# Pooled keys split 112 and 32, one copy of their transposes, and the mixing's hand-overs ahead of the dense chunks

## Chip, cores and metric

The kernel runs on one core of a Trainium2 chip. The metric is the device time of one execution in microseconds, the median of several runs. TensorE (PE) multiplies matrices, VectorE (DVE), ScalarE (ACT) and GpSimd (POOL) work on elements, SyncE (SP) issues the loads and stores.

## What is computed

Two attentions are added and then go through a channel mixing layer and a gated convolution layer. Cut to what matters here:

```python
# q, k, v: [4 batches, 8 heads, 576 tokens, 64]
q_d = q.reshape(B, H, 144, 4, D).mean(axis=3)      # the same for k_d, v_d
out_up = np.repeat(sm_attn(q_d, k_d, v_d), 4, axis=2)       # pooled attention
mask = np.abs(pos[:, None] - pos[None, :]) < 4
out_local = softmax(where(mask, scale * q @ k.T, -1e9)) @ v # local attention
x = out_up + out_local                                      # [4, 576, 512]
h = x.T @ U @ V             # U: 576 x 32, V: 32 x 576, mixes the tokens
u = x + h.T
x = u + relu(u @ w_ch1) @ w_ch2                             # 512 -> 2048 -> 512
h = relu(x @ w_in)                                          # 512 -> 1024
out = (h * sigmoid(conv3(h, conv_w))) @ w_out
```

## The kernel before

Two heads make a pair, 16 pairs in all (NP). The attention part is a software pipeline with one pass per pair and two more at its end: in pass n TensorE makes the local scores of pair n (ten windows of 58 queries against 64 keys, L490 and L496), the local transposes of pair n-2 (L526), the down mixing of pair n-4 (L590, five blocks of tokens, the last with 64 rows), the first half of the up mixing of pair n-5 (L612), the pooled transposes of pair n-2 (L516, in two sets of four), the pooled scores of pair n (L509), the second half of the up mixing, the local output (L553) and the pooled output (L563) of pair n-2, and last the token transposes of pair n-3 (L577). From pass 16 on there are no new pairs, and parts of the dense layer (`hidden`, L480 to L482) stand between these steps.

The other engines' shares of a pass are: VectorE takes the maxima of the local scores (L937), subtracts them (L941, L944), adds the up mixing to x (`add_mix`, L1000), makes the remainder of z (`residual_z`, L993), the pooled maxima (L950), the sums (L955, L960), stores the pair (`store_pair`, L978 and L984), takes reciprocals (L964) and pools q and k of the next pair (L933). ScalarE takes the exponentials (L765 local, L780 pooled) and copies what TensorE left in PSUM: the local transposes (L790), the two sets of pooled transposes (L795, L799), the pooled output (`odt`, L805), the tokens (`xq`, L811) and z (`round_z`, L817). GpSimd normalises both (L402, L394), pools v (L383, L389), and splits the dense weights into two parts (L425, L427), one per pass in `SPLIT_AT`; in pass 2 it also splits the up-mixing weights (`split_mix`, L409 and L412).

The order on each engine is the order in which the code is written; engines wait for each other only through semaphores. PSUM is laid out by hand: the local transposes, the first set and second set of pooled transposes, the up mixing and the token transposes share banks 4 and 5, so that each of them waits for the one before it to be read. For instance the token transposes begin only when VectorE has added the second half of the up mixing:

```python
def tokens(n):
    pe.wait_ge(pair_stored, n + 1)
    pe.wait_ge(pdt1_ready, min(n + 2, NP))
    ...
    elif n >= 2:
        pe.wait_ge(u_stored, 2 * (n - 2) + 2)
```

The local output waits for z's remainder (`zlo_ready`), and the local scores of pair n wait for `lsub_ready` of pair n-1. Loads go out from one queue in the order of the code; q and k, the pooled values (`vg`) and the windows of v (`vw`) have three buffers each.

## Time and profile before

| | |
|---|---|
| median of 3 runs | 738.63 us (738.4 to 741.43) |
| the profiled execution | 738.5 us, its span 736.7 us |
| TensorE busy | 726.0 us of the span |
| VectorE, ScalarE, GpSimd busy | 296.9, 233.3, 178.9 us |
| granted TensorE clock | 1.00 throughout, that is 2.4 GHz |

The times in rows are microseconds from the start of the span. A product's duration in a row runs to its modelled end and overlaps the next one's; the pace is read from one start to the next.

### The profile page before, as it was taken

What the parts mean: (1) busy time and instruction counts of PE and PEld (TensorE: products, weight loads), DVE (VectorE), ACT (ScalarE), POOL (GpSimd) and SP (SyncE); (2) the same over time, 40 slices, a digit from 0 to 9 for tenths busy, and PEclk for the clock granted to TensorE, in tenths of its full rate; (3) what the DMA queues carried; (4) which work ended last, traced back from release to release, by engine and by line L of the source; (5) the groups of instructions that cost most, each with busy time, mean ns of one, the idle gap of its engine ahead of it and who ended that gap; (6) DMA issues with size and microseconds to landing.
All of it is one profiled execution on the core that took longest, in us unless ns stands there. A gap on an engine that the chain in (4) does not pass through costs nothing.

```text
span 736.7 us, 12190 instructions
## 1 busy us (share of the span) xinstructions
PE 726.0 (99%) x4961; PEld 636.0 (86%) x4961; DVE 296.9 (40%) x534; ACT 233.3 (32%) x547; POOL 178.9 (24%) x230
## 2 busy tenths in 40 slices
PE   8899998999999999999999999999999999999998
PEld 4688887888888888888888888888888888888887
DVE  6899993211221112211221113111384665739291
ACT  3666764111111112110210111110173644637271
POOL 7898879970000000000000003434100000000000
PEclk9999999999999999999999999999999999999999
DMA  9766443440000000000000001210000001010101
GB/s 299 251 205 225 172 131 88 136 121 1 1 0 1 1 1 0 1 1 0 1 1 1 0 1 44 57 49 24 0 1 32 22 13 39 1 51 2 52 1 51
DMA packets 16230, 38.28 MB, mean 52 GB/s; under 512 B 1968, under 2 KB 4528, under 8 KB 16176
## 3 DMA queue, kind: packets, MB, share of 16 engines
q1 hardware_dynamic: 16176, 37.51, 16.0%
q8 instruction: 40, 0.66, 0.4%
q14 instruction: 14, 0.11, 0.1%
HBM read 32.78 MB, written 4.72 MB: 51 GB/s over the span
## 4 chain that ended last, share of the span: by engine, by line
PE 95%; POOL 3%; issue 1%; DMA 1%; DVE 0%; ACT 0%; SPq 0%; POOLq 0%
PE ps L480 27%; PE ps L482 27%; PE ps L481 27%; PE ps L590 3%; PE ps L553 2%; PE ps L577 1%; PE ps L563 1%; PE ps L526 1%; PE ps L516 1%; PE ps L496 1%; PE ps L509 1%; PE ps L612 1%; DMA qk<-qk_t 1%; POOL vt L383 1%; POOL pl L394 1%
## 5 line engine op out<-in xcount | busy, mean ns | idle before, releaser
L1013 DVE SCALAR_TENSOR_TENSOR h_lo<-ps,h_hi 128x462 fp32r<-128x462 f32 (+1 forms) x80 | 51.1, 639 | 316.9 <-ACT h_hi L829 316.9
L829 ACT ACTIVATE h_hi<-ps 128x462 fp32r<-128x462 f32 (+1 forms) x80 | 44.5, 557 | 336.7 <-PE ps L482 336.5
L480 PE MATMUL ps<-x_hi,wa_a 128*128 128x462 f32 (+1 forms) x320 | 119.6, 374 | 0.0
L481 PE MATMUL ps<-x_lo,wa_a 128*128 128x462 f32 (+1 forms) x320 | 119.4, 373 | 0.0
L482 PE MATMUL ps<-h_hi,wb 128*128 128x462 f32 (+1 forms) x320 | 119.3, 373 | 0.0
L482 PE MATMUL ps<-x_hi,wa_a 128*128 128x462 f32 (+1 forms) x320 | 119.2, 372 | 0.0
L480 PE MATMUL ps<-h_hi,wb 128*128 128x462 f32 (+1 forms) x320 | 119.1, 372 | 0.0
L481 PE MATMUL ps<-h_lo,wb 128*128 128x462 f32 (+1 forms) x320 | 118.6, 370 | 0.0
L425 POOL CAST wa_a<-stage 128x512 fp32r<-128x512 f32 x16 | 9.8, 612 | 303.4 <-PE ps L482 303.4
L480 PEld LDWEIGHTS ps<-x_hi,wa_a 128*128 128x128 f32 x320 | 60.4, 189 | 7.2
L482 PEld LDWEIGHTS ps<-h_hi,wb 128*128 128x128 f32 x320 | 60.2, 188 | 7.2
L481 PEld LDWEIGHTS ps<-x_lo,wa_a 128*128 128x128 f32 x320 | 60.5, 189 | 6.8
L481 PEld LDWEIGHTS ps<-h_lo,wb 128*128 128x128 f32 x320 | 60.2, 188 | 7.0
L482 PEld LDWEIGHTS ps<-x_hi,wa_a 128*128 128x128 f32 x320 | 60.2, 188 | 6.8
L480 PEld LDWEIGHTS ps<-h_hi,wb 128*128 128x128 f32 x320 | 60.3, 188 | 6.6
L480 PE MATMUL ps<-g_hi,wa_b 128*128 128x462 f32 (+1 forms) x160 | 59.7, 373 | 0.0
L482 PE MATMUL ps<-x_hi,wa_b 128*128 128x462 f32 (+1 forms) x160 | 59.5, 372 | 0.0
L480 PE MATMUL ps<-x_hi,wa_b 128*128 128x462 f32 (+1 forms) x160 | 59.5, 372 | 0.0
L481 PE MATMUL ps<-g_lo,wa_b 128*128 128x462 f32 (+1 forms) x160 | 59.5, 372 | 0.0
L481 PE MATMUL ps<-x_lo,wa_b 128*128 128x462 f32 (+1 forms) x160 | 59.5, 372 | 0.0
L482 PE MATMUL ps<-g_hi,wa_b 128*128 128x462 f32 (+1 forms) x160 | 59.5, 372 | 0.0
L470 POOL COPY hh<-hh 128x2 f32<-128x2 f32 x32 | 6.0, 187 | 136.9 <-ACT hh L878 136.9
(100 smaller groups left out, 1056.2 us busy)
## 6 DMA issues: line engine op xcount, KB each, us to landing
stage<-w_slots SPq DMA_DIRECT2D x48, 256.0 KB, 2.7
qk<-qk_t SPq DMA_DIRECT2D x16, 586.0 KB, 5.9
vw<-v_win SPq DMA_DIRECT2D x16, 320.0 KB, 3.0
vg<-v_grp SPq DMA_DIRECT2D x16, 288.0 KB
out_t<-ostage SPq DMA_DIRECT2D x12, 231.0 KB, 2.1
out_t<-ostage SPq DMA_DIRECT2D x4, 230.5 KB, 2.0
out_t<-ostage SPq DMA_DIRECT2D x4, 230.0 KB, 2.1
um<-u_mix SPq DMA_DIRECT2D x1, 320.0 KB, 10.7
```

Of the source, the lines that this page charges most:

```text
L383: g.tensor_tensor(vt[:], vg[:, r, :, 0:2, :].rearrange("p k f d -> p k (f d)"), vg[:, r, :, 2:4, :].rearrange("p k f d -> p k (f d)"), ALU ...
L394: g.tensor_tensor(probs, probs, rec[:, n % 2, 0:NW].unsqueeze(2).to_broadcast([128, NW, KW]), ALU.mult).then_inc(pl_ready, 1)
L425: g.tensor_copy(slot[:, 0, :], stage[:, n % STAGES, :]).then_inc(hi_split, 1)
L480: t.matmul(dst, w_lo, a_hi, start=start, stop=False)
L481: t.matmul(dst, w_hi, a_lo, start=False, stop=False)
L482: return t.matmul(dst, w_hi, a_hi, start=False, stop=stop)
L496: last = t.matmul(sl[64 * c:64 * c + QB, h, i, :], qk[d, r, 0, FACTOR - 1 + at:FACTOR - 1 + at + QB], qk[d, r, 1, at:at + KW], start=False ...
L509: last = t.matmul(sd[:, h, a, :], qkd[d, n % 2, 0, a * GH:(a + 1) * GH], qkd[d, n % 2, 1, :], start=True, stop=True, skip_group_check=True)
L553: t.matmul(ps[HD * h:HD * h + HD, 6 + i % 2, at:at + QB], vw[keys, r, 2 * i + c, :], plt[keys, n % 2, i, c, :], start=True, stop=True, ski ...
L590: last = t.matmul(z_ps, um[0:rows, blk, :], xq[0:rows, n % 2, blk, :], start=blk == 0, stop=blk == TB - 1, skip_group_check=True)
L829: a.activation(h_hi[:, m % 4, 0:TILES[tile]], h_ps(m, TILES[tile]), ACT.Relu).then_inc(hhi_ready, 1)
L1013: v.scalar_tensor_tensor(h_lo[:, m % 4, 0:w], h_ps(m, w), 0.0, h_hi[:, m % 4, 0:w].bitcast(F32), ALU.max, ALU.subtract).then_inc(hlo_ready, 1)
```

## The change

The 144 pooled keys were cut in two halves of 72. They are now cut in 112 (`KM`) and 32 (`KR`). For the first part there is one product per head and half of the queries over 112 rows; the 32 last keys of the four (head, half) pairs stand below each other, 32 rows each, in one tile of 128 rows. So five transposes replace eight, one copy replaces two, and the pooled output is written as [head, half, 72 queries] in banks 6 and 7. The normalised values go to a tile of their own (`pn`), by two instructions. The pooled values are loaded as 128 rows of 4 x 192 numbers (of each row 64 for the last keys) in place of 72 rows of 2 x 4 x 128.

The down mixing uses all 128 rows in its last block as well (the rows of `um` beyond the tokens hold zeros). The remainder of the up-mixing weights is made by one VectorE instruction over all rows, in pass 4, where GpSimd had two over 32 rows each in pass 2. One weight split leaves pass 3 and comes after the loop. In the first four passes local exponentials stand ahead of the copies, and reciprocals and pooling ahead of the stores; the pooled scores of pair 2 stand ahead of the transposes.

```diff
-SPLIT_AT = (3, 4, 5, 6, 7, 8, 9, 10)
+SPLIT_AT = (4, 5, 6, 7, 8, 9, 10)
 # normalise_pooled (GpSimd)
-                g.tensor_tensor(pd[:, n % RING, :, :], pd[:, n % RING, :, :],
-                                rec[0:GH, (n + 1) % 2, NW:].unsqueeze(2).to_broadcast([GH, 4, GROUPS]),
-                                ALU.mult).then_inc(pd_ready, 1)
+                g.tensor_tensor(pn[:, n % 2, 0:4 * KM].rearrange("p (e k) -> p e k", e=4), pd[:, n % RING, :, 0:KM],
+                                scale.to_broadcast([GH, 4, KM]), ALU.mult)
+                g.tensor_tensor(pn[:, n % 2, 4 * KM:].rearrange("p (e k) -> p e k", e=4), pd[:, n % RING, :, KM:],
+                                scale.to_broadcast([GH, 4, KR]), ALU.mult).then_inc(pd_ready, 1)
 # split_mix (GpSimd); its remainder is residual_vm (VectorE) now
-                for low in (slice(RANK, 2 * RANK), slice(3 * RANK, 4 * RANK)):
-                    g.tensor_tensor(vm4[low, :], vm[low, :], vm4[low, :].bitcast(F32),
-                                    ALU.subtract).then_inc(vm_made, 1)
+                v.scalar_tensor_tensor(vm4[:], vm4[:].bitcast(F32), take[:, 0:1], vm[:], ALU.mult,
+                                       ALU.add).then_inc(vm_made, 1)
 # pooled_transposes (TensorE)
-                        last = t.transpose(pt0[:, k, a * GH:(a + 1) * GH],
-                                           pd[:, n % RING, 2 * h + a, k * GH:(k + 1) * GH], idf[0:GH, 0:GH])
+                for e in range(4):
+                    t.transpose(pt[0:KM, e, :], pn[:, n % 2, KM * e:KM * e + KM], idf[0:GH, 0:GH])
+                t.transpose(pt[:, 4, :], pn[:, n % 2, 4 * KM:], idf[0:GH, 0:GH]).then_inc(pdt_made, 1)
 # pooled_output (TensorE)
-                for k in range(2):
+                for a in range(2):
                     for h in range(2):
                         d = slice(HD * h, HD * h + HD)
-                        last = t.matmul(x_d[d, :], vd[:, r, k, d], pdt[:, n % 2, h, k, :], start=k == 0,
-                                        stop=k == 1, skip_group_check=True)
+                        t.matmul(x_d[d, a, :], vd[0:KM, r, d], pdt[0:KM, n % 2, 2 * h + a, :], start=True,
+                                 stop=False, skip_group_check=True)
+                for a in range(2):
+                    for h in range(2):
+                        keys = slice(KR * (2 * h + a), KR * (2 * h + a) + KR)
+                        last = t.matmul(x_d[HD * h:HD * h + HD, a, :], vd[keys, r, 2 * HD:], pdt[keys, n % 2, 4, :],
+                                        start=False, stop=True, skip_group_check=True)
 # mix_down (TensorE)
-                    last = t.matmul(z_ps, um[0:rows, blk, :], xq[0:rows, n % 2, blk, :],
+                    last = t.matmul(z_ps, um[:, blk, :], xq[:, n % 2, blk, :],
```

The first place is TensorE's program in an even pass (pass 7, say); `ps` is PSUM, `pl` and `pd` (now `pn`) the local and pooled probabilities, `xq` and `um` the tokens and U, `plt` and `pdt` the transposed probabilities, `vw` and `vd` the values. Before:

```order
L526 MATMUL ps<-idf,pl 128x122 x5
L590 MATMUL ps<-xq,um 128x128 x5
L612 MATMUL ps<-vm,z 128x288
L516 MATMUL ps<-idf,pd 72x72 x4
L509 MATMUL ps<-qkd 72x144 x4
L516 MATMUL ps<-idf,pd 72x72 x4
L612 MATMUL ps<-vm,z 128x288
L553 MATMUL ps<-plt,vw 64x58 x20
L563 MATMUL ps<-pdt,vd 64x144 x4
L577 MATMUL ps<-idf,xt 128x128 x4
```

And with the change, on the same engine at the same place:

```order
L524 MATMUL ps<-idf,pl 128x122 x5
L594 MATMUL ps<-xq,um 128x128 x5
L616 MATMUL ps<-vm,z 128x288
L533 MATMUL ps<-idf,pn 112x72 x4
L534 MATMUL ps<-idf,pn 128x72
L514 MATMUL ps<-qkd 72x144 x4
L616 MATMUL ps<-vm,z 128x288
L550 MATMUL ps<-plt,vw 64x58 x20
L561 MATMUL ps<-pdt,vd 64x72 x4
L566 MATMUL ps<-pdt,vd 64x72 x4
L580 MATMUL ps<-idf,xt 128x128 x4
```

The second set of transposes is gone from behind the pooled scores, and the pooled output has become two sets of four.

The second place is VectorE's program in an even pass (`nmaxl` are the local maxima, `xt` is x). Before:

```order
L937 TENSOR_REDUCE nmaxl<-ps 128x10
L941 TENSOR_TENSOR pl<-ps,nmaxl 128x2x3x64
L944 TENSOR_TENSOR pl<-ps,nmaxl 128x2x2x64
L1000 TENSOR_TENSOR xt<-ps,xt 128x288
L993 TENSOR_TENSOR z<-ps,z 64x128
L950 TENSOR_REDUCE ps<-ps 72x2x2
```

With the change, at the same place:

```order
L940 TENSOR_REDUCE nmaxl<-ps 128x10
L1011 TENSOR_TENSOR xt<-ps,xt 128x288
L998 TENSOR_TENSOR z<-ps,z 64x128
L946 TENSOR_TENSOR pl<-ps,nmaxl 128x2x3x64
L949 TENSOR_TENSOR pl<-ps,nmaxl 128x2x2x64
L955 TENSOR_REDUCE ps<-ps 72x2x2
```

The first addition of the mixing and z's remainder now stand between the maxima and their subtraction.

The third place is VectorE's program in pass 17, the last of the loop. Before:

```order
L1000 TENSOR_TENSOR xt<-ps,xt 128x288
L1013 SCALAR_TENSOR_TENSOR h_lo<-ps,h_hi 128x462
L993 TENSOR_TENSOR z<-ps,z 64x128
L1000 TENSOR_TENSOR xt<-ps,xt 128x288
L978 TENSOR_TENSOR xt<-ps,odt 128x232 x2
```

With the change, at the same place:

```order
L1011 TENSOR_TENSOR xt<-ps,xt 128x288
L998 TENSOR_TENSOR z<-ps,z 64x128
L1011 TENSOR_TENSOR xt<-ps,xt 128x288
L1024 SCALAR_TENSOR_TENSOR h_lo<-ps,h_hi 128x462
L983 TENSOR_TENSOR xt<-ps,odt 128x232 x2
```

The remainder of the dense chunk (`h_lo`) has moved behind z's remainder and the second addition. On ScalarE `round_z` likewise stands ahead of the copy of the pooled transposes and of `relu`, and in all passes from 0 on the pooled bias and the first two pooled exponentials now stand ahead of the copy of the pooled output.

## Rows read from the trace of the kernel before

**Rows 1.** The page, the chain that ended last: shares of the span by engine.

```profile
PE 95%; POOL 3%; issue 1%; DMA 1%; DVE 0%; ACT 0%; SPq 0%; POOLq 0%
```

**Rows 2.** Stretch 56 to 64: busy us per engine, granted clock, DMA share, GB/s.

```profile
core 0: us, PE busy (x) PEld busy (x) DVE busy (x) ACT busy (x) POOL busy (x), PEclk, DMA share, GB/s
56.00:64.00 8.00, 8.00 (x160) 6.64 (x149) 7.63 (x16) 5.67 (x24) 7.10 (x7) 1.00 0.67 226
```

**Rows 3.** Timeline of TensorE, one even pass: start, duration, line, operands.

```profile
56.23 0.74 PE L526 MATMUL ps<-idf,pl 122*128 122x122 f32 x5
56.81 1.48 PE L590 MATMUL ps<-xq,um 128*128 128x128 f32 x10
58.22 0.40 PE L612 MATMUL ps<-vm,z 128*128 128x288 f32 x1
58.45 0.41 PE L516 MATMUL ps<-idf,pd 72*72 72x72 f32 x4
58.80 0.71 PE L509 MATMUL ps<-qkd 64*72 64x144 f32 x8
59.44 0.45 PE L516 MATMUL ps<-idf,pd 72*72 72x72 f32 x4
59.69 0.38 PE L612 MATMUL ps<-vm,z 128*128 128x288 f32 x1
60.00 0.91 PE L553 MATMUL ps<-plt,vw 64*64 64x58 f32 x40
60.84 0.71 PE L563 MATMUL ps<-pdt,vd 72*64 72x144 f32 x8
61.48 0.77 PE L577 MATMUL ps<-idf,xt 128*128 128x128 f32 x5
...
63.16 0.32 PE L526 MATMUL ps<-idf,pl 122*128 122x122 f32 x1
```

**Rows 4.** Timeline of TensorE within the same down mixing, single instructions.

```profile
57.60 0.28 PE L590 MATMUL ps<-xq,um 128*128 128x128 f32 x1
57.80 0.37 PE L590 MATMUL ps<-xq,um 64*128 64x128 f32 x1
```

**Rows 5.** Timeline of VectorE in the same pass.

```profile
58.01 0.56 DVE L941 TENSOR_TENSOR pl<-ps,nmaxl 128x384 f32<-128x384 f32 x1
...
58.81 0.45 DVE L1000 TENSOR_TENSOR xt<-ps,xt 128x288 f32<-128x288 f32 x1
59.50 0.30 DVE L993 TENSOR_TENSOR z<-ps,z 64x128 fp32r<-64x128 f32 x1 [0.24 <-ACT z L817]
59.82 0.76 DVE L950 TENSOR_REDUCE ps<-ps 72x4 f32<-72x576 f32 x1
60.62 0.46 DVE L1000 TENSOR_TENSOR xt<-ps,xt 128x288 f32<-128x288 f32 x1
60.99 0.82 DVE L955 TENSOR_REDUCE sums<-pl 128x10 f32<-128x640 f32 x1
```

**Rows 6.** Groups of ScalarE, 49 to 98 us: count, busy us, mean ns.

```profile
L821 ACT CAST x_hi<-xt 128x462 fp32r<-128x462 f32 x4 | 2.3, 566 | 0.0
```

**Rows 7.** The start: GpSimd, TensorE, the load of q and k, DMA share.

```profile
26.61 2.89 POOL L412 TENSOR_TENSOR vm<-vm 32x576 fp32r<-32x576 f32 x2
...
26.20 0.43 PE L490 MATMUL ps<-mask,idb 128*128 128x320 bf16 x2
...
30.77 0.44 PE L516 MATMUL ps<-idf,pd 72*72 72x72 f32 x4 [1.44 <-POOL pd L402]
...
L282 SPq DMA_DIRECT2D qk<-qk_t x1: 375/375/375, 12.8 to 12.8; - x1
...
DMA to landing us min/median/max: 13.0/13.0/13.0
...
16.00:24.00 8.00, 6.06 (x128) 4.48 (x127) 5.23 (x11) 4.89 (x16) 6.23 (x7) 1.00 0.99 325
```

**Rows 8.** The end, pass 16: VectorE and TensorE.

```profile
116.39 0.64 DVE L1013 SCALAR_TENSOR_TENSOR h_lo<-ps,h_hi 128x462 fp32r<-128x462 f32 x1 [1.07 <-ACT h_hi L829]
117.07 0.29 DVE L993 TENSOR_TENSOR z<-ps,z 64x128 fp32r<-64x128 f32 x1
...
117.51 0.91 PE L553 MATMUL ps<-plt,vw 64*64 64x58 f32 x40 [1.30 <-DVE z L993]
```

More of the change, by code:

```diff
@@ L33 @@
 GH = GROUPS // 2
+KR = 32
+KM = GROUPS - KR
 QB = 58
@@ L40 @@
 PAIRS = HEADS // 2
+VC = 2 * HD + HD
 NP = BATCH * PAIRS
@@ L122, in build @@
         biasd = sb("biasd", [GH, 2, 4], stack=att)
-        sb("att_rest", [128, 2544], stack=att)
+        take = sb("take", [128, 1], stack=att)
+        pn = sb("pn", [GH, 2, 4 * KM + 4 * KR], stack=att)
+        sb("att_rest", [128, -2 * 4 * GROUPS + 2543], stack=att)
         xq = sb("xq", [128, 2, TB, 128], stack=att)
@@ L388, in pool_values @@
                     pool.wait_ge(av_ready, n - RING + 1)
-                g.tensor_tensor(vd[:, r, :, :], vt[:, :, 0, :], vt[:, :, 1, :], ALU.add).then_inc(v_pooled, 1)
+                g.tensor_tensor(vd[:, r, :], vt[:, 0, :], vt[:, 1, :], ALU.add).then_inc(v_pooled, 1)
             def normalise_local(n):
@@ L450, in _ @@
             normalise_pooled(NP - 1)
-            for n in range(8, 2 * MC):
+            for n in range(len(SPLIT_AT), 2 * MC):
                 if W_ORDER[n] == ("w2", 8):
-                    pool.wait_ge(pt1_ready, NP)
+                    pool.wait_ge(pdt_made, NP)
                 if W_ORDER[n] in (("w2", 12), ("w1", 8)):
@@ L511, in pooled_scores @@
                 last.then_inc(sd_ready, 1)
-            def pooled_transposes(n, h):
-                for a in range(2):
-                    for k in range(2):
-                        last = t.transpose(pt0[:, k, a * GH:(a + 1) * GH],
-                                           pd[:, n % RING, 2 * h + a, k * GH:(k + 1) * GH], idf[0:GH, 0:GH])
-                return last
             def transposes(n):
@@ L658, in _ @@
                 if n in (1, 2):
-                    keep_busy(6)
+                    keep_busy(6 if n == 1 else 3)
+                if n == 2:
+                    pooled_scores(n)
+                    keep_busy(3)
                 if n == NP:
@@ L670, in _ @@
                 if n >= 2:
-                    first_transposes(n - 2)
-                if n < NP:
+                    pooled_transposes(n - 2)
+                if n < NP and n != 2:
                     pooled_scores(n)
-                else:
+                if n >= NP:
                     hidden(0, n - NP, (KC - 1,))
@@ L791, in copy_transposed, with copy_pooled @@
                        slots[:, 0:NI, :].rearrange("p i (c q) -> p i c q", c=2)[:, :, :, 0:QB]).then_inc(plt_ready, 1)
[L793 to L799 removed]
+            def copy_pooled(n):
+                act.wait_ge(pdt_made, n + 1)
+                if n >= 2:
+                    act.wait_ge(av_ready, n - 1)
+                a.copy(pdt[:, n % 2, :, :], pt).then_inc(pdt_ready, 1)
             def copy_pooled_output(n):
@@ L1017, in _ @@
             v.memset(zeros[:], 0.0).then_inc(zeros_made, 1)
-            v.memset(slots[:, TB - 1, :], 0.0).then_inc(zeros_made, 1)
+            v.memset(ps[:, 5, 0:128 + 5 * GH], 0.0).then_inc(zeros_made, 1)
             v.memset(sums[:, :, :, 0:1], 1.0).then_inc(eps_made, 1)
             v.memset(sums[:, :, :, 1:2], 1e-9).then_inc(eps_made, 1)
+            for c in range(COPIES):
+                v.memset(take[RANK * c:RANK * c + RANK, :], -float(c % 2))
             dve.wait_ge(eps_made, 2)
@@ L1040, in _ @@
                     guarded_sums(n)
+                if n >= NP:
+                    residual_h(0, n - NP)
                 if n == 2:
                     dve.wait_ge(consts_made, 5 + BATCH)
+                if n < 4:
+                    reciprocals(n)
+                    if n + 1 not in EARLY:
+                        pool_qk(n + 1)
+                if n == 4:
+                    residual_vm()
                 if 2 <= n < NP + 2:
                     store_pair(n - 2)
-                if n < NP:
+                if 4 <= n < NP:
                     reciprocals(n)
-                if n + 1 < NP and n + 1 not in EARLY:
-                    pool_qk(n + 1)
+                    if n + 1 < NP:
+                        pool_qk(n + 1)
             residual_h(0, 2)
```

92 lines of the change are left out of this document (43 added, 49 removed).

## The prediction

> **What bounds the kernel now.** I read the chain that ended last first: 95% of it is TensorE and 3% GpSimd [rows 1], so only what shortens TensorE's stream, or a stretch in which TensorE waits, can pay. The dense layers fill the last four fifths of the span and are left as they were. The change lies in the attention passes, before about 140 us, so I went through these in three stretches: a start in which GpSimd and loads are late, ten even passes, and the end, where dense chunks are laid between the last passes.
>
> In an even pass TensorE goes from one start of the local transposes to the next in 6.93 us (56.23 to 63.16) with no gap: each group begins where the one before it stops [rows 3]. VectorE is nearly as full, 7.63 of 8 us [rows 2], with one idle piece of 0.24 us per pass, ahead of z's remainder [rows 5]. So a cut in TensorE's work is worth a few tenths a pass before VectorE, or a loop through both, takes over.
>
> **The last block of the down mixing.** The L590 products start every 0.113 us while blocks are full (56.81 to 57.60 is seven of them), but the two of the 64-row block take 0.20 us, and the two from 57.80 to the up mixing at 58.22 take 0.42 together [rows 3, 4]. A full block should go on at 0.113: ten of them are 1.13 us instead of 1.41, -0.28 a pass. Bounds: 0 (the price lies in the last block whatever its rows) to -0.29.
>
> **Pooled transposes.** Eight of 72x72 took 0.35 and 0.25 us [rows 3]; five with the same 72 columns streamed should take about 0.40, so -0.20, bounds 0 and -0.25. ScalarE's second copy goes, and with it the second hand-over.
>
> **Pooled output.** Four products over 72 rows and 144 columns (eight instructions) took 0.64 us, 60.84 to 61.48 [rows 3]. Now there are four of 112 rows and four of 32 rows, 72 columns each. By columns the first four cost half, 0.32 us. The second four are new: the trace has no 32-row product. From below, the 40 instructions of the local output need 0.84 us, 0.021 each on quarter tiles, so eight could take 0.17. From above, the 64-row block's price of 0.20 each makes 1.6 us. The shapes are nearest to the local output's (narrow, spread over the array), so I take 0.17 plus about 0.3 for the two changes of shape: the whole output 0.80 us, +0.16; ends 0.5 and 2.2 (1.6 with the old 0.64). The Trainium skill, "TensorEngine Tiling (Array Packing)", Key Properties, says that changing the tiling mode drains the engine; the step from full blocks to the 64-row block in rows 4 agrees with it, at about 0.09 us beyond the pace. Going by that rule alone the new output has one more such drain and stays near 0.6 to 0.8 us; the rows' upper end is the harsher.
>
> **The even pass after.** TensorE's own work: 6.93 - 0.28 - 0.20 + 0.16 = 6.61 us. But the edit also puts VectorE's first addition of the mixing and z's remainder ahead of its two subtractions, and this closes a loop: local transposes 0.58, down mixing 1.13, up mixing 0.40 to its end, then on VectorE the addition 0.37 (as 60.62 to 60.99), z's remainder 0.32, the subtractions 0.80 (58.01 to 58.81), the pooled maxima 0.80, the second addition 0.46, a signal back of 0.15 (VectorE's z ends at 117.36, TensorE starts at 117.51), and TensorE's token transposes and next scores, 61.48 to 63.16, 1.68 [rows 3, 5, 8]. The sum is 6.69 us. It beats TensorE's 6.61, so the pass should be 6.7 us, -0.23, and TensorE should be seen waiting before the token transposes, for the second addition, which lets go of their bank.
>
> Not all ten gain. In the four passes in which ScalarE rounds x (0.57 us each, [rows 6]) two exponentials and this rounding now stand ahead of the copy of the pooled output that VectorE's stores wait for. I count these four as no gain (bounds: the -0.23 kept, or +0.2 each). One pass holds VectorE's new 128x576 remainder of the up-mixing weights: the h_lo instruction has the same form and takes 0.64 us for 462 columns [rows 8], so 0.80, of which VectorE's slack hides about 0.3: +0.5. Middle: 6 x -0.23 + 0.5, about -0.9.
>
> **The start.** GpSimd's two quarter subtractions hold it for 2.89 us, and TensorE then waits 1.44 us for the normalised pooled keys behind them [rows 7]. They leave GpSimd, and one weight split leaves pass 3. With the later z that came of it, about -1.7. Against it: each load of the pooled values grows from 288 to 384 KB (192 floats x 4 x 128 rows). The load of q and k for pass 4, issued at 12.8, lands 13.0 us later, at 25.8, and its scores begin at 26.20 [rows 7]: the cover is 0.4 us, under a queue that is 0.99 busy at 325 GB/s. Four pooled-value loads stand ahead, 4 x 96 KB, at that rate 1.2 us; part of it may be had back since 72 rows don't divide evenly over 16 engines, so 1.0 (bounds 0 and 1.2), of which 0.6 comes through, to TensorE and to VectorE's pooling, which in this pass now comes ahead of its stores. A longer first clearing of PSUM and pooled scores put ahead of the transposes add perhaps 0.2 (bounds 0, 0.5). Start: -0.9.
>
> GpSimd's other terms cost nothing: its pooling of the values shrinks with the columns per row, its normalising grows by one instruction, and between them it stays under the pass. The eighth weight split moves behind the loop, needed only by a chunk some 40 us later. If that cover were gone it would cost its own 1.9 us.
>
> **The end.** VectorE took h_lo (116.39, 0.64) before z's remainder (117.07), and TensorE's local output waited 1.30 us for z [rows 8]; the next pass repeats this, so 2.6 us. With round_z ahead of relu and z's remainder ahead of h_lo this z is there about 0.3 us before it is wanted; if not, the cover is the last chunk of the dense products, 0.63 us. Five down mixings save 5 x 0.28 = 1.4. Two sets of transposes give 0.4, two outputs take 0.3. End: -4.1.
>
> **Sum.** -0.9 - 0.9 - 4.1 = -5.9 against the profiled execution's 738.5 us, which is within 0.2 of the median 738.63: 732.6 us. A measurement of this kernel tells about 0.5%, 3.7 us, from no change.
>
> **Rivals.**
> 1. *Slow row tiles* (the other side). If each 32-row instruction costs 0.20 us as the 64-row block's do, the output is 2.2 us, TensorE's pass 6.61 + 1.4 = 8.0, +1.1 over twelve passes, +13, less the 4 of the end that stay: about 748. It decides from an output of about 1.4 us. For it: rows 4 are the only products over part of the rows with one tile in use at a time. Against it: local scores and outputs use part tiles cheaply. Chance 0.08; an output of 1.0 to 1.4, giving 734 to 738, 0.12. The draining rule of the Trainium skill, "TensorEngine Tiling (Array Packing)", Key Properties, speaks for this side.
> 2. *The full block saves nothing.* Then the loop is 6.97 us, the middle is +0.5 and the end -2.7: 735.4 to 737. Against it is the even pace of the eight before. Chance 0.07.
> 3. *Loads bind the start.* If the next q and k are late as well by their 1.2 us each with no cover, two more passes lose 1: 734 to 736. For it is the queue, full to 32 us; against, pass 5's load has 4 us of cover. Chance 0.10.
> 4. *The forecast*, 730.5 to 734.5: 0.63.
>
> The range takes the bounds of the loads (-0.6), the transposes and the rounding passes (-1) below, and rivals 2, 3 and the dearer output above: 730.3 to 737.0. Faster by over 0.5% (under 734.9): the forecast and half of rivals 3 and of the dear output, 0.73. Within it 0.19, slower 0.08.
>
> **What would show it.** Down mixing at 1.13 us a pass; the pooled output at 0.8; an even pass of 6.7 with TensorE waiting for VectorE ahead of the token transposes; about 6.9 in the four rounding passes; TensorE or VectorE waiting for q and k around 26 us; no wait of 1.3 us for z at the end. The forecast is wrong if the output passes 1.2 us, or if the loop holds a wait that I did not see, most likely for ScalarE's order (exponentials ahead of the pooled output's copy).

## The result, and the profile after

The change makes the kernel faster: 730.99 us (median, 730.1 to 731.85) against 738.62 (738.4 to 741.43). The ratio is 0.9879, 95% interval 0.9858 to 0.9900. A second measurement gave 730.97 us and 0.9855 (0.9821 to 0.9889). The first ratio times 738.62 is 729.7 us. The gain is larger than forecast: by the ratio the time lies just below the range of 730.3 to 737.0, while the median itself lies just inside it.

The profiled execution took 730.6 us with a span of 728.6, 8.1 us less than before. I cut both traces at the same four events (the times are us), and the dense layers behind the last of them are alike to 0.1 us. A negative difference is time gained:

| stretch | before | after | difference | forecast |
|---|---|---|---|---|
| start of the span to the first pooled scores | 6.64 | 6.95 | +0.31 | part of a +0.2 in "start" |
| from there to the 4th start of the local transposes (pass 5) | 28.81 | 26.57 | -2.24 | |
| both together, "start" | 35.45 | 33.52 | -1.93 | -0.9 |
| from pass 5 to pass 15, "middle" | 69.32 | 68.20 | -1.12 | -0.9 |
| from pass 15 to the first product with `wb`, "end" | 35.70 | 30.66 | -5.04 | -4.1 |

The first stretch differs from one execution to the next: one and the same program took 6.58 and 7.27 us for it (the traces of the kernel with h_lo first, below). So its +0.31 tells nothing.

The page's chain that ended last says what [rows 1] said, with VectorE in the place of GpSimd:

```profile
PE 93%; DVE 5%; ACT 2%; issue 1%; ACTq 0%; DVEq 0%
```

An even pass of TensorE, to be laid beside [rows 3] (start, duration, line, operands):

```profile
53.90 0.74 PE L524 MATMUL ps<-idf,pl 122*128 122x122 f32 x5
54.47 1.29 PE L594 MATMUL ps<-xq,um 128*128 128x128 f32 x10
55.52 0.38 PE L616 MATMUL ps<-vm,z 128*128 128x288 f32 x1
55.74 0.41 PE L533 MATMUL ps<-idf,pn 72*112 72x72 f32 x4
55.99 0.23 PE L534 MATMUL ps<-idf,pn 72*128 72x72 f32 x1
56.14 0.71 PE L514 MATMUL ps<-qkd 64*72 64x144 f32 x8
56.78 0.40 PE L616 MATMUL ps<-vm,z 128*128 128x288 f32 x1
57.11 0.91 PE L550 MATMUL ps<-plt,vw 64*64 64x58 f32 x40
57.95 0.47 PE L561 MATMUL ps<-pdt,vd 112*64 112x72 f32 x8
58.35 0.35 PE L566 MATMUL ps<-pdt,vd 32*64 32x72 f32 x8
58.81 0.74 PE L580 MATMUL ps<-idf,xt 128*128 128x128 f32 x5
...
60.47 0.32 PE L524 MATMUL ps<-idf,pl 122*128 122x122 f32 x1
```

From start to start the pass is 6.57 us in place of 6.93. The ten products of the down mixing take 1.05 (54.47 to 55.52) where they took 1.41; the five pooled transposes take 0.40 (0.25 and 0.15), and the two halves of the pooled output 0.40 and 0.35 (the second from 58.35 to the end of its last product at 58.70). By VectorE's rows of the same pass, the loop of the forecast can be followed:

```profile
55.94 0.46 DVE L1011 TENSOR_TENSOR xt<-ps,xt 128x288 f32<-128x288 f32 x1
56.42 0.29 DVE L998 TENSOR_TENSOR z<-ps,z 64x128 fp32r<-64x128 f32 x1
56.75 0.56 DVE L946 TENSOR_TENSOR pl<-ps,nmaxl 128x384 f32<-128x384 f32 x1
57.23 0.41 DVE L949 TENSOR_TENSOR pl<-ps,nmaxl 128x256 f32<-128x256 f32 x1
57.56 0.75 DVE L955 TENSOR_REDUCE ps<-ps 72x4 f32<-72x576 f32 x1
58.22 0.44 DVE L1011 TENSOR_TENSOR xt<-ps,xt 128x288 f32<-128x288 f32 x1
```

TensorE's token transposes start at 58.81, that is 0.59 after the second addition began and some 0.1 after TensorE's own last product ends. VectorE has no idle piece left, where [rows 5] had one of 0.24. The stretch of 8 us says it as shares:

```profile
core 0: us, PE busy (x) PEld busy (x) DVE busy (x) ACT busy (x) POOL busy (x), PEclk, DMA share, GB/s
56.00:64.00 8.00, 7.90 (x166) 6.48 (x167) 7.84 (x18) 5.14 (x17) 7.32 (x9) 1.00 0.80 281
```

Not all ten passes are even. Starting with pass 5 they take 7.24, 6.57, 6.57, 6.57, 6.74, 6.82, 6.99, 7.00, 6.99, 6.71. The first holds VectorE's remainder of the up-mixing weights, and the four from 6.82 to the second 6.99 hold the roundings of x.

In the last passes the order is turned round against [rows 8]. TensorE:

```profile
111.85 0.29 PE L616 MATMUL ps<-vm,z 128*128 128x288 f32 x1
112.08 0.91 PE L550 MATMUL ps<-plt,vw 64*64 64x58 f32 x40
```

and VectorE:

```profile
111.56 0.29 DVE L998 TENSOR_TENSOR z<-ps,z 64x128 fp32r<-64x128 f32 x1
...
112.64 0.64 DVE L1024 SCALAR_TENSOR_TENSOR h_lo<-ps,h_hi 128x462 fp32r<-128x462 f32 x1
```

z is ready before TensorE asks for it, and the local output follows the up mixing at once.

The loads are the surprise. The q and k of pass 4 are issued at 12.5 us and land 9.9 us later, at 22.4, where they landed at 25.8 [rows 7], though each load of pooled values ahead of them had grown by a third. The issue of 12.5 us, and the stretches 8 to 16 and 16 to 24 us:

```profile
qk<-qk_t SPq DMA_DIRECT2D x1, 586.0 KB, 9.9
...
8.00:16.00 8.00, 7.97 (x121) 4.22 (x120) 7.62 (x16) 4.83 (x20) 7.47 (x14) 1.00 1.03 406
16.00:24.00 8.00, 6.35 (x145) 4.75 (x148) 5.96 (x13) 4.60 (x15) 6.64 (x9) 1.00 1.00 380
```

### The profile page after: what moved, and what is told of

It reads as the page before. It is cut to its first block, busy times and chain, and to the rows that moved or that the text cites. A ratio compares the mean times of both kernels' runs of the same rounds, so it can differ in the third digit from the quotient of the medians.

```text
span 728.6 us, 12380 instructions
## 1 busy us (share of the span) xinstructions
PE 718.6 (99%) x5041; PEld 632.9 (87%) x5041; DVE 296.9 (41%) x539; ACT 232.2 (32%) x531; POOL 171.7 (24%) x244
## 4 chain that ended last, share of the span: by engine, by line
PE 93%; DVE 5%; ACT 2%; issue 1%; ACTq 0%; DVEq 0%
PE ps L485 28%; PE ps L487 28%; PE ps L486 28%; PE ps L594 2%; PE ps L654 1%; PE ps L580 1%; DVE qkd L936 1%; PE ps L501 1%; PE ps L524 1%; PE ps L550 1%; PE ps L514 1%; ACT pl L770 1%; DVE pl L946 1%; DVE nmaxl L940 1%; PE ps L616 1%
```

## The experiments

All are edits of the kernel before or after; ratios are to the kernel before, timed beside them, so that they can differ a little from the ratio of two medians of this table. The stretches of the table above were read in each trace (us):

| kernel | median | ratio, 95% | start | middle | end |
|---|---|---|---|---|---|
| before | 738.62 | | 28.81 | 69.32 | 35.70 |
| before, full last block | 736.42 | 0.9961 (0.9943 to 0.9980) | 28.80 | 68.68 | 34.11 |
| before, z's remainder first | 735.76 | 0.9943 (0.9921 to 0.9965) | 28.81 | 69.31 | 33.03 |
| changed | 730.99 | 0.9879 (0.9858 to 0.9900) | 26.57 | 68.20 | 30.66 |
| changed, 64-row block | 735.58 | 0.9945 (0.9924 to 0.9967) | 26.82 | 70.97 | 32.61 |
| changed, subtractions first | 732.08 | 0.9868 (0.9835 to 0.9900) | 26.50 | 69.99 | 30.83 |
| changed, h_lo first | 734.24 | 0.9904 (0.9868 to 0.9940) | 26.57 | 68.21 | 34.01 |
| changed, roundings early | 728.69 | 0.9825 (0.9789 to 0.9861) | 26.57 | 66.78 | 30.66 |
| changed, remainder on GpSimd | 730.47 | 0.9877 (0.9855 to 0.9899) | 26.57 | 69.04 | 30.68 |
| the last two together | 729.09 | 0.9849 (0.9821 to 0.9876) | 26.58 | 65.96 | 30.66 |

"Start" here runs from the first pooled scores, since what comes ahead of them differs between executions. The expectations number the starts of the local transposes by their pass: the second is that of pass 2, the fifth that of pass 5.

**The even pass.** The theory is the forecast's: a loop from TensorE's mixing through VectorE and back. Its rival is that VectorE alone is the bound.

```diff
 # before, full last block
-                    last = t.matmul(z_ps, um[0:rows, blk, :], xq[0:rows, n % 2, blk, :],
+                    last = t.matmul(z_ps, um[:, blk, :], xq[:, n % 2, blk, :],
```

> The kernel before, with the last block of the down mixing over 128 rows and nothing else. Theory A (a 64-row block pays for its shape): the down mixing takes 1.04 us instead of 1.41, the start of the up mixing moves up, and the even pass becomes 6.93 - 0.37 = 6.56 us if TensorE alone sets it; VectorE needs about 6.55 itself, so 6.6. Over ten even passes and the end that is -4.5 to -5.5 us. Theory B (VectorE's order, the old second set of transposes and ScalarE's queue hold the pass): the product group gets shorter, but the pass stays at 6.8 or more and the whole gains under 2 us.

The price of the 64-row block is gone here too, but the pass only fell to 6.86 us, and the whole gained 2.2 us. TensorE first (the second row is the last of the ten products), then ScalarE:

```profile
63.22 1.28 PE L589 MATMUL ps<-xq,um 128*128 128x128 f32 x10
...
64.23 0.28 PE L589 MATMUL ps<-xq,um 128*128 128x128 f32 x1
64.58 0.37 PE L611 MATMUL ps<-vm,z 128*128 128x288 f32 x1
```

```profile
63.70 0.20 ACT L779 ACTIVATION_READ_ACCUMULATOR pd<-ps,biasd 72x1 f32 x1
63.80 0.64 ACT L789 COPY plt<-ps 128x580 f32<-128x580 f32 x1
```

The last product of the mixing starts at 64.23, and the up mixing only at 64.58, 0.14 after ScalarE's copy of the local transposes ends (64.44); in the change 0.04 lies between the two starts (55.48 and 55.52). The copy stood behind four pooled exponentials, while in the change only two stand there. By these rows that is why the edit is worth only 0.07 us a pass alone; ScalarE's order by itself was not tried in the kernel before. Within the change the same edit is worth 0.38:

```diff
 # changed, 64-row block
-                    last = t.matmul(z_ps, um[:, blk, :], xq[:, n % 2, blk, :],
+                    last = t.matmul(z_ps, um[0:rows, blk, :], xq[0:rows, n % 2, blk, :],
```

> The changed kernel with the last block of the down mixing over 64 rows, as before the change. Theory A (the loop over the down mixing, the first addition, the subtractions, the second addition and the token transposes sets the even pass): all of the 0.37 us comes back, the pass is 6.57 + 0.37 = 6.94 us, and with the end the time grows by 15 x 0.37 = 5 us or a little more. Theory B (VectorE's own work sets the pass at about 6.55): TensorE has 0.17 us of slack in it, and the pass grows by only 0.2, the time by 3 us.

The even pass became 6.95 us, +0.38, and VectorE now waits ahead of the first addition, where it had no wait in the change:

```profile
57.30 0.46 DVE L1012 TENSOR_TENSOR xt<-ps,xt 128x288 f32<-128x288 f32 x1 [0.33 <-PE ps L617]
```

So the loop had no slack for a longer mixing: what TensorE's mixing loses, the pass loses. The rival is not excluded at 6.57 us itself. VectorE is full there, its first addition starts (55.94) as its maxima end, and the two bounds lie within about 0.04 us of each other. A still shorter mixing was not tried, and by these rows it would gain nothing.

```diff
 # changed, subtractions first
+                if n < NP:
+                    less_maxima(n)
                 if n >= 5:
                     add_mix(n - 5, 0)
                 if n >= 4:
                     residual_z(n - 4)
-                if n < NP:
-                    less_maxima(n)
```

> The changed kernel with VectorE's two subtractions back in front of the first addition of the mixing and z's remainder. Theory A (the loop through this order sets the even pass of 6.57 us): without it the pass goes to VectorE's own work, about 6.45 to 6.5 us, -0.5 to -1 us in all. Theory B (VectorE is full either way, 7.90 of 8 us busy): the pass stays at 6.55 to 6.6 and the time within 0.3 us. Theory C (the order was needed, since z's remainder or the first addition now comes later for TensorE's second half of the up mixing): the pass grows by 0.1 or more.

The even pass became 6.71 us, and TensorE waited 0.23 for VectorE's addition at its second up mixing (57.53). VectorE had no idle piece in it either: its same instructions stand a little wider apart. So VectorE's new order is worth 0.14 us a pass. The total tells less, because one pass in this trace has a wait of another kind, told below.

**The rounding passes.**

```diff
 # changed, roundings early: ahead of local_exponentials, not behind the pooled ones
+                if n == ROUND_AT:
+                    act.wait_ge(u_stored, 2 * KC)
+                if ROUND_AT <= n < ROUND_AT + KC:
+                    round_x(0, (n - ROUND_AT,))
                 if 4 <= n < NP:
                     local_exponentials(n)
```

> The changed kernel with ScalarE's four roundings of x moved from ahead of the copy of the pooled output to ahead of the local exponentials, where ScalarE waits about 1.0 us for VectorE's subtractions in each pass. Theory A (in the four passes of 7.0 us the rounding delays the copy that VectorE's stores wait for): they go to 6.57 us, -1.6 us in all. Theory B (these passes are long for another reason, the token copy behind the tokens): they stay near 7.0, within 0.3 us.

The four passes took 6.53 to 6.58 us, and this kernel is faster than the change, 728.69. Of the 2.2 us between the two spans 1.4 are the middle; the rest lies before the first pooled scores (6.16 for 6.95), where executions differ. Where the copy of the pooled output stood behind the rounding, TensorE started its local transposes 0.21 us late, for ScalarE's copy of the tokens, and its token transposes 0.27 late, for VectorE's second addition:

```profile
74.03 0.71 PE L524 MATMUL ps<-idf,pl 122*128 122x122 f32 x5 [0.21 <-ACT xq L814]
79.09 0.74 PE L580 MATMUL ps<-idf,xt 128*128 128x128 f32 x5 [0.27 <-DVE xt L1011]
```

These are rows of the changed kernel. With the roundings early the first wait is gone and the second is the 0.1 of every even pass. Both edits, of ScalarE and of VectorE, together:

> The changed kernel with both VectorE's subtractions first and ScalarE's roundings ahead of the local exponentials. Theory A (both orders cost): -2 to -2.6 us against the changed kernel. Theory B (only the roundings do): -1.6 us, as with them alone. Theory C (the subtractions first shorten ScalarE's idle time ahead of the local exponentials, where the roundings now lie, so that they collide): less is gained than with the roundings alone.

The median was 730.68 us (0.9853, 0.9819 to 0.9887) and the even pass 6.72. Less is gained than with the roundings alone, as theory C had it, but not for its reason: the two don't collide. The roundings save 1.55 us of the middle here (68.44, for 69.99 with the subtractions alone) and 1.42 in the change, and the subtractions first simply cost time.

**The end.**

```diff
 # changed, h_lo first; its two lines go from behind the sums
+                if n >= NP:
+                    residual_h(0, n - NP)
                 if n >= 4:
                     residual_z(n - 4)
```

> The changed kernel with the dense remainder h_lo ahead of z's remainder again on VectorE in the two last passes; ScalarE keeps the new order. Theory A (this order alone made TensorE wait 1.30 us for z): both waits come back, +2.0 to +2.6 us. Theory B (ScalarE's order, round_z ahead of relu, is the main part): h_lo waits for relu, so z's remainder is late anyway, and the growth is larger than 2.6; if the two are independent and ScalarE's order alone is enough, it is under 0.5.

```profile
113.40 0.91 PE L550 MATMUL ps<-plt,vw 64*64 64x58 f32 x40 [1.61 <-DVE z L998]
```

The wait is back, and the end is 3.35 us longer: two waits of about 1.6, where the kernel before had two of 1.30. The opposite test is the kernel before with this order alone:

```diff
 # before, z's remainder first; h_lo goes behind the second addition
-                if n >= NP:
-                    residual_h(0, n - NP)
                 if n >= 4:
                     residual_z(n - 4)
```

> The kernel before, in which only VectorE's order at the end is that of the change: z's remainder ahead of h_lo. Theory on the end: both waits of TensorE for z (1.30 us each by the trace, 1.67 us each by the change with the old order) go, and the profile's span falls from 736.7 to 733.4 to 734.2, all of it after the fifteenth start of the local transposes. Theory on the clock: of 57 executions of the kernel before, 37 had a mean granted clock of 0.988 to 0.998 and took 739.6 to 746.1 us, while the 20 at 1.000 took 738.1 to 739.2; in one trace the clock is 0.50 right behind the second wait for z. If that wait is what the clock falls after, nearly all executions here are at 0.999 or 1.000 and lie within 1.5 us of each other, at about 735.5. If the clock falls for another reason: again over a third of them below 0.999, up to 5 us longer.

It gained 2.67 us at the end, two waits of 1.30, with ScalarE's order as before. So VectorE's order alone is what the waits hang on. Why are they longer in the change? The pass of 116.39 in [rows 8] and the same pass of the change with h_lo first begin so:

```profile
112.50 0.69 PE L526 MATMUL ps<-idf,pl 122*128 122x122 f32 x5
```

```profile
108.73 0.69 PE L524 MATMUL ps<-idf,pl 122*128 122x122 f32 x5
...
112.28 0.64 DVE L1024 SCALAR_TENSOR_TENSOR h_lo<-ps,h_hi 128x462 fp32r<-128x462 f32 x1 [1.12 <-ACT h_hi L832]
```

Counted from there, TensorE is done with what stands ahead of the local output at 3.71 before (117.51 less the wait) and at 3.06 now, 0.65 earlier, through shorter mixing and transposes. But h_lo starts only 0.34 earlier (3.55 for 3.89). The difference of 0.31 is what each wait has grown by.

**The start.** A two by two of the new orders of the first passes and the place of the remainder, in the changed kernel; then VectorE's order apart from the other two:

```diff
 # remainder on GpSimd again (in split_mix), VectorE's left out
+                for low in (slice(RANK, 2 * RANK), slice(3 * RANK, 4 * RANK)):
+                    g.tensor_tensor(vm4[low, :], vm[low, :], vm4[low, :].bitcast(F32),
+                                    ALU.subtract).then_inc(vm_made, 1)
-                if n == 4:
-                    residual_vm()
 # old orders: VectorE's, and likewise ScalarE's exponentials and TensorE's pooled scores of pair 2
-                if n < 4:
-                    reciprocals(n)
-                    if n + 1 not in EARLY:
-                        pool_qk(n + 1)
```

> The changed kernel, with the remainder of the up-mixing weights back on GpSimd in pass 2 (two instructions over 32 rows) and VectorE's single one taken out. Theory A (these 2.9 us on GpSimd were the wait of 1.44 us in the start): TensorE waits about 1.5 us for the normalised pooled keys in pass 4 again, while pass 4's VectorE part gets 0.8 us shorter; together +0.7 to +1.3 us against the changed kernel. Theory B (the gain of the start is the earlier loads'): the pooled keys are there in time, and the time is that of the changed kernel or 0.5 us less, as VectorE has one instruction less.

> The changed kernel, with the three orders of the start put back as before: TensorE's pooled scores of pair 2 after the pooled transposes again, ScalarE's local exponentials of the first four pairs after its copies, VectorE's reciprocals and pooling of q and k for the first four passes after its stores. Everything else as in the change, and GpSimd is still without the remainder. From the second start of the local transposes to the fifth one the kernel before took 20.03 us and the change 16.95. The forecast's theory (GpSimd's 2.89 us of remainder were what held the start): that stretch stays within 0.5 us of 16.95, total within 0.5 us of 731. Rival (the reciprocals that come ahead of the stores let GpSimd's normalising start earlier, and it is this that ends the waits for the pooled keys): the stretch goes back to 18.5 to 20 us, TensorE waits again over 1 us for GpSimd ahead of the pooled transposes, and the total is 732.5 to 734.5.

> As the kernel with the three old orders of the start, and the two quarter remainders of the up-mixing weights are back on GpSimd too (VectorE's remainder left out). With the new orders this return of the remainder cost nothing (16.95 us from the second to the fifth start of the local transposes). If orders and remainder each suffice to keep the start short (the slack of one hides the other), this kernel alone goes to 19.5 to 20 us in that stretch while the one with the old orders alone stays under 18. If the orders are all of it, the two are alike within 0.5 us there. Total 733 to 735 in both cases, less the 0.5 us that VectorE's pass with the remainder costs.

> The changed kernel with GpSimd's quarter remainders back, and VectorE's order of the first four passes as before (reciprocals and the pooling of q and k after the stores); the new orders of TensorE and ScalarE stay. From the first pooled scores to the fifth start of the local transposes the old orders with this remainder took 28.14 us, the new ones 26.57. If the reciprocals ahead of the stores are what lets GpSimd begin its normalising early enough to hide the remainder: about 28.1, with a wait of TensorE of over 1 us for GpSimd's normalised keys. If ScalarE's or TensorE's order does it: about 26.6.

> The same with the orders exchanged: VectorE's new order stays, TensorE's and ScalarE's orders of the start are as before, and the remainder is on GpSimd. If VectorE's order alone hides the remainder: 26.4 to 26.7 us from the first pooled scores to the fifth start of the local transposes. If it needs ScalarE's exponentials (the sums that the reciprocals are taken of) to come earlier as well: 27.5 to 28.1, since VectorE then waits for them at the place where its reciprocals now stand.

| first pooled scores to pass 5, us | remainder on VectorE | on GpSimd |
|---|---|---|
| all orders new | 26.57 | 26.57 |
| old orders | 26.38 | 28.14 |
| VectorE's order new, the others old | | 27.01 |
| VectorE's order old, the others new | | 28.16 |

The medians are 731.16 us for the old orders and 731.39 with GpSimd's remainder as well, then 731.17 for VectorE's order alone new and 732.18 for VectorE's alone old. They differ too little to tell; the stretches do. In the stretch that the expectations name, from pass 2 to pass 5, the old orders took 17.61 and with GpSimd's remainder 19.37; the change takes 16.95. But with TensorE's old order pass 2 begins 0.85 us sooner after the first pooled scores (8.77 for 9.62), which that stretch leaves out; this is why the table counts from these, and why totals of 733 to 735 were too high a forecast. Two results lie between their forecasts: 17.61, and the 27.01 of VectorE's order alone. In this last kernel GpSimd's keys are in time, but TensorE waits for VectorE's stores, which now come later:

```profile
27.72 1.35 PE L599 MATMUL ps<-xq,um 128*128 128x128 f32 x10 [0.70 <-DVE xt L989]
```

The orders of TensorE and ScalarE, worth nothing by themselves (28.16 for 28.14), take that wait away. GpSimd with the old orders and the remainder, and TensorE behind it:

```profile
26.44 2.90 POOL L422 TENSOR_TENSOR vm<-vm 32x576 fp32r<-32x576 f32 x2
29.42 0.93 POOL L411 TENSOR_TENSOR pn<-pd,rec 72x448 f32<-72x448 f32 x1
```

```profile
30.76 0.46 PE L538 MATMUL ps<-idf,pn 72*112 72x72 f32 x4 [1.63 <-POOL pn L413]
```

and GpSimd with the new orders and the remainder:

```profile
19.61 0.94 POOL L411 TENSOR_TENSOR pn<-pd,rec 72x448 f32<-72x448 f32 x1 [0.97 <-DVE rec L974]
...
24.43 2.88 POOL L422 TENSOR_TENSOR vm<-vm 32x576 fp32r<-32x576 f32 x2
27.39 0.93 POOL L411 TENSOR_TENSOR pn<-pd,rec 72x448 f32<-72x448 f32 x1
```

The 2.9 us are the same; counted from the first pooled scores (6.93 and 6.49) GpSimd begins them 1.6 us earlier, since the reciprocals of the pass before came ahead of VectorE's stores. Then the normalised keys are ready at 28.64 and TensorE comes for them at 28.73. So either edit removes this wait, and the two together remove no more than one. The first of these expectations had its rival right in the number, but not in the reason: the loads are those of the change also in the kernel with the old orders, and there the wait is back.

**The loads.** The kernel before with its loads of pooled values padded with rows that nobody reads:

```diff
-        vg = sb("vg", [GH, RING, 2, FACTOR, 128], stack=att)
+        vg = sb("vg", [128, RING, 2, FACTOR, 128], stack=att)    # or 80, or 112 rows
```

> The kernel before, with each load of the pooled values padded from 72 to 128 rows of 4 KB (288 to 512 KB, 3.6 MB more in all); the rows beyond 72 hold zeros and no instruction reads them. Theory A (a load over 72 rows uses the 16 DMA engines unevenly, and bytes are not what counts): the moved GB/s rises to about 380 to 400 in 8 to 24 us, q and k of pass 4 land before 25.8 us or at most there, and the time stays within 1 us of before, as the wait that bounds the start is GpSimd's. Theory B (bytes count, as the prediction assumed): four loads of 224 KB more push that landing by 2.2 to 2.7 us to about 28, the scores of pass 4 wait for it, and the time grows by 1 to 2 us.

> The kernel before, with each load of pooled values padded from 72 to 80 rows (288 to 320 KB; 80 is 5 x 16). With 128 rows the moved GB/s in 8 to 16 and 16 to 24 us were 409 and 397, with 72 rows 331 and 325. If rows that divide evenly over the 16 engines are what counts: about 400 GB/s in both stretches, and the load of q and k for pass 4 lands 10 to 11.5 us after its issue. If the number of rows itself counts (nearer to 128 is faster): 335 to 350 GB/s, landing 12 to 13 us. Total as before within 1 us in both cases.

> The kernel before, with each load of pooled values padded from 72 to 112 rows. GB/s moved in 8 to 16 and 16 to 24 us were 331 and 325 with 72 rows, 313 and 334 with 80, 409 and 397 with 128. If the rate rises with the number of rows: 370 to 400 in both. If it takes the full 128 rows: 310 to 340.

| rows of the load | KB | GB/s in 8 to 16 and 16 to 24 us | q and k of pass 4, issue to landing, us | median us | ratio |
|---|---|---|---|---|---|
| 72 | 288 | 331, 325 | 13.0 | 738.62 | |
| 80 | 320 | 313, 334 | 13.3 | 738.89 | 0.9990 (0.9968 to 1.0011) |
| 112 | 448 | 346, 354 | 14.3 | 739.24 (one run) | |
| 128 | 512 | 409, 397 | 11.0 | 740.45 | 1.0001 (0.9983 to 1.0019) |

With 128 rows, q and k of pass 4 landed at 23.8 us instead of 25.8 although each load of pooled values ahead of them was 78% larger, and the start was no shorter, since nothing there waited for them. With 80 and with 112 rows, multiples of 16, they landed no earlier than with 72: my reason in the forecast (72 rows don't divide over 16 engines) falls. The 346 and 354 GB/s of 112 rows lie between the two forecasts for them. With 112 rows the wait that I had forecast for the change shows, small:

```profile
27.16 0.45 PE L490 MATMUL ps<-mask,idb 128*128 128x320 bf16 x2 [0.16 <-DMA qk<-qk_t]
```

The start is 28.82 us there, as before: the wait for GpSimd behind it became shorter. The Trainium skill, "DMA: Bandwidth & Descriptors", "The descriptor swizzle", has, for a transfer to 128 partitions, partitions 0 to 63 written through the even ports and 64 to 127 through the odd ones. If the same holds for fewer rows, 72, 80 and 112 rows all leave the even ports with as much to do as 128 do, and more rows should cost no time. The trace agrees only in part: 128 rows cost none, but they were also 2.0 us quicker than 72, and 112 rows were 1.3 us slower, which the rule alone does not give. No run here shows a port; why 128 rows do so much better than 112 stays open.

**The changed kernel again, and a wait without a releaser.**

> The changed kernel once more, beside the others. Its pass from 60.47 to 67.21 us was 0.17 us longer than the even ones, and in three kernels that differ little from it the same pass was 0.4 to 1.5 us longer, with TensorE waiting for nothing that the trace names. If that wait is the execution's (it comes and goes with the same program): another length of this pass here, by up to 1.5 us. If it belongs to the program: 6.7 again. Total 730.5 to 731.5.

> The changed kernel with ScalarE's four roundings of x ahead of the local exponentials (728.7 us measured so) and GpSimd's quarter remainders back in place of VectorE's (one pass 6.72 in place of 7.24 us). If the two add up, as the loop's theory says, since they touch different passes: span 0.5 us under 726.4, about 725.9, total about 728.2. If the pass after it only takes up the time, as 726.4.

The pass that took 6.74 us took 7.28 in the same program run again, and 6.74 to 8.11 in its relatives. So the length of the wait is the execution's. TensorE starts late with nothing to wait for:

```profile
67.57 0.71 PE L529 MATMUL ps<-idf,pl 122*128 122x122 f32 x5 [1.48 <-issue]
```

At the same time SyncE's issue of a load takes long, 1.18 us where its likes take 0.43, in this kernel (the remainder on GpSimd):

```profile
65.17 1.18 SPq L295 DMA_DIRECT2D vg<-v_grp  x1
```

and in the stretch 64 to 66 us one packet for instructions (packets, MB, share) is under way among the loads:

```profile
q8 instruction: 1, 0.02, 3.0%
```

The Trainium skill, "Runtime: NRT & Kernel Launch", "Instruction fetch mechanics", has engines fetch instructions in blocks, at a cost that it calls "mostly hidden". The rows allow that the wait is such a fetch behind the loads, but they don't show it: a packet for instructions is there every 5 to 7 us, at 64.8 also in the trace of the change, where TensorE waits only 0.11, and issues of 0.88 and 1.22 us stand in kernels without such a wait. It wasn't tested, and the cause stays open. The wait lengthens single traces: without it the middle of the remainder on GpSimd would be about 67.7 and not 69.04. The two edits of the second expectation do add up in their stretches: from the first pooled scores to the first product with `wb` they take 123.20 us together, and 124.01 with the roundings alone, of which 0.28 is this wait. The totals don't show it: the medians are 729.09 and 728.69, and both spans 726.4.

## Why the forecast was right in direction and short in size

**Down mixing.** Forecast 1.13 us, measured 1.05. The full block removed the 64-row price, and the products start every 0.112 us as the forecast had it. But ten products are nine such steps: the up mixing starts 0.04 after the last of them (55.48, 55.52). The mechanism was right, the saving 0.08 too small.

**Pooled transposes** 0.40, as forecast. **Pooled output** 0.69 (24.90 to 25.59, where nothing waits behind it), forecast 0.80: the second four, of 32 rows, take 0.29, much nearer to the 0.17 of the local output's pace than to the 1.6 of the 64-row price. So rival 1 falls.

**Even pass.** Forecast 6.69, measured 6.57. The loop closes as written (the 64-row block in the change shows it), with the mixing at 1.05 for 1.13 and 0.04 less in the rest. That the rest is so near is in part luck: the first addition took 0.48 for 0.37, and the pooled maxima 0.66 for 0.80. I had also not seen that VectorE alone is full at this same length. The wait that I expected ahead of the token transposes is 0.1 us. Rival 2 falls with the full block, though the kernel before with only this edit behaves as rival 2 says, for a reason that the rival does not name: by its rows, ScalarE's copy behind four exponentials.

**Rounding passes** 6.82 to 7.00, forecast 6.93, for the reason given. The pass with VectorE's weight remainder is 0.67 over an even one (7.24), and 0.53 longer than the same pass without it (6.71), forecast 0.5. Middle: -1.12 for -0.9.

**The start is the step that failed.** It gave -1.93 for -0.9. Three of its terms, one by one:

- The forecast had the loads' growth land q and k 1.0 us later, with 0.6 of it coming through to TensorE. This was wrong in sign: they landed 3.4 us earlier, and no wait for them stands in the trace. I had priced bytes at the rate of 72-row loads, while the change also loads over 128 rows, and moved 406 and 380 GB/s. So the term is 0 and not 0.6, and rival 3 falls.
- The three passes of the start had cuts of their own, 0.67 us (28.81 to 28.14, old orders and GpSimd's remainder kept), which I had counted at nothing. The first mixing is 0.25 of it, if it is worth there what the 64-row block costs the change (26.82 for 26.57). The rest wasn't tried by itself; 0.25 lies in pass 2, in which the second set of transposes fell away.
- The 1.7 for GpSimd's remainder was right in size under the old orders (28.14 to 26.38, 1.76). But the new orders alone are worth 1.57 (28.14 to 26.57), and the two are not added but overlap. This I had not seen.

The +0.2 for the larger clearing and the pooled scores put ahead became 0.31 + 0.19 (26.38 to 26.57), of which the 0.31 may be the execution's. The sum: 0.31 - 0.67 - 1.76 + 0.19 = -1.93.

**The end** was mis-sized: 5.04 for 4.1. The term for the two z waits, 2.6, is right in the kernel before (2.67) and too small in the changed one, 3.35, since what stood ahead of the waits grew shorter than h_lo's path did. The other 1.69 (35.70 to 34.01, the change with h_lo first) stand for a forecast of 1.5; the full block alone gives 1.59 of them.

By the spans the change saved 8.1 us for a forecast of 5.9: 1.0 of the difference lies in the start, 0.9 in the end and 0.2 in the middle. The ratio makes the gain larger still (729.7 us), and for that the forecast had no term: in part of the executions the kernel before runs a while at a lower clock, as the last section tells.

## What to carry to other kernels

Price a removed wait in the kernel as it will be, not as it is: an edit that shortens the work ahead of a late hand-over makes that hand-over's wait longer, and two edits that each remove the same wait don't add up. A load's cost is not its bytes alone: here 512 KB over 128 partitions were out of the way sooner than 288 KB over 72. And when an engine gains in a loop, look at what the other engines still hold ahead of the copy that closes it: the same full block gave 0.07 us a pass in the kernel before, where four exponentials stood ahead of a copy, and 0.38 within the change, and moving four roundings took another 1.4 us off the middle.

## What the hardware showed beside this

**The granted clock falls behind TensorE's waits, in part of the executions.** Of 75 executions of the kernel before, timed beside all these, 30 had a mean granted clock of 0.999 or 1.000 and took 738.1 to 739.2 us; 45 had 0.988 to 0.998 and took 739.6 to 746.1. (An expectation above counts 57, 20 and 37: at that time they were 62, 24 and 38.) In the changed kernel with h_lo first, 4 of 12 were at 0.995 and 3.5 to 4.4 us above the median of the others (medians of all 734.24 and, again, 734.37 us, ratio 0.9923, 0.9894 to 0.9953):

> The changed kernel with h_lo ahead of z's remainder, once more, for the number of its executions. Of six, two had a mean granted clock of 0.995 and took 3.5 us longer. If the two waits for z bring that, again some of them below 0.999 at 735 to 741 us, and the rest at 733.4 to 735; if those two were chance, all at 733.4 to 735.

The profile fell on one of these. Its waits for z, on TensorE, and its stretches:

```profile
114.92 0.91 PE L550 MATMUL ps<-plt,vw 64*64 64x58 f32 x40 [1.61 <-DVE z L998]
125.14 0.91 PE L550 MATMUL ps<-plt,vw 64*64 64x58 f32 x40 [1.60 <-DVE z L998]
```

```profile
108.00:116.00 8.00, 6.39 (x85) 5.76 (x85) 3.74 (x12) 3.88 (x12) 6.39 (x10) 1.00 0.00 1
116.00:124.00 8.00, 7.54 (x55) 6.56 (x51) 1.34 (x4) 2.91 (x6) 7.68 (x9) 0.79 0.48 135
124.00:132.00 8.00, 6.86 (x80) 6.18 (x81) 2.28 (x6) 1.46 (x3) 7.68 (x9) 0.79 0.46 133
132.00:140.00 8.00, 8.00 (x52) 7.44 (x51) 4.34 (x10) 1.87 (x5) 7.68 (x9) 1.00 0.45 147
```

Each wait is followed by a mean clock of 0.79, so part of the stretch lies at the lower of the two levels (1.2 GHz), and the end is 3.05 us longer (37.06 for 34.01). Without the waits for z it is rare: 1 of 8 executions of the kernel before with z first (738.27 us, 0.995), and in 66 of the change and its relatives without them none below 0.998. So the order at the end is worth more than its own 3.35 us on average, and this is why a measured ratio (0.9855) can lie below that of two spans at full clock (0.989).

The waits for z are not the only ones. The profile of the kernel with loads of 80 rows, at 0.995, has the lower clock behind the second wait for z and also in the start, behind TensorE's wait of 1.13 us for the pooled keys, which ended at 30.60:

```profile
32.00:40.00 8.00, 7.95 (x124) 6.46 (x123) 6.08 (x12) 4.57 (x16) 7.35 (x8) 0.79 0.63 203
```

Its start is 1.78 us longer than that of the kernel before (30.59 for 28.81) and its end 1.56 (37.26 for 35.70). The change removes this wait as well. What makes one execution's clock fall there and not another's stays open.
